# An output gate from the exponential, summed and inverted on VectorE, in a fused mLSTM, gated MLP and attention kernel

## What was changed

ScalarE computes exp(-x) of the gate in place of its sigmoid. VectorE waits for it in the settle step, forms (1 + exp(-x)) times the denominator over 320 columns into Y, and takes the reciprocal of those 320 columns in place of the 8 denominators. GpSimd does one product, Y times T, in place of two. The wait on the gate moves from GpSimd to VectorE.

```diff
-KST, KAY = 3 * (NC - 1) + 1, 2
+KST, KAY = 3 * (NC - 1) + 1, 3
...
-        den, rden = sb("den", [P, H]), sb("rden", [P, 2, H])
+        den = sb("den", [P, H])
...
                 r = c % 2
                 pool.wait_ge(rden_ready, m + 1)
-                pool.tensor_tensor(T[:, r, :, 0:D], T[:, r, :, 0:D], rden[:, r, :].unsqueeze(2).to_broadcast([P, H, D]),
-                                   ALU.mult).then_inc(t_norm, 1)
-                pool.wait_ge(t_norm, m + 1)
-                pool.wait_ge(sig_ready, b + 1)
                 Yc = Y[:, c, :].rearrange("p (h d) -> p h d", h=H)
                 pool.tensor_tensor(Yc, Yc, T[:, r, :, 0:D], ALU.mult).then_inc(y_ready, 1)
...
                 act.wait_ge(o_ld, 16 * b + 16)
-                act.activation(Yf, Yf, ACT.Sigmoid).then_inc(sig_ready, 1)
+                act.activation(Yf, Yf, ACT.Exp, scale=-1.0).then_inc(sig_ready, 1)
...
                 yc.step(V.tensor_tensor(den[:, :], den[:, :], Tr[:, :, D], ALU.max))
                 yc.wait()
-                V.reciprocal(rden[:, r, :], den[:, :]).then_inc(rden_ready, 1)
+                dve.wait_ge(sig_ready, b + 1)
+                Yc = Y[:, c, :].rearrange("p (h d) -> p h d", h=H)
+                yc.step(V.scalar_tensor_tensor(Yc, Yc, 1.0, den[:, :].unsqueeze(2).to_broadcast([P, H, D]), ALU.add, ALU.mult))
+                yc.wait()
+                V.reciprocal(Yc, Yc).then_inc(rden_ready, 1)
                 yc.end()
```

More of the change, by code:

```diff
@@ L325, in build @@
         kw_ready, p_ready, o_full, o_read = sem("kw_ready"), sem("p_ready"), sem("o_full"), sem("o_read")
-        achain, ychain, rden_ready, t_norm, y_ready = sem("achain"), sem("ychain"), sem("rden_ready"), sem("t_norm"), sem("y_ready")
+        achain, ychain, rden_ready, y_ready = sem("achain"), sem("ychain"), sem("rden_ready"), sem("y_ready")
         t_in = sem("t_in")
```

## What the kernel has to compute

```python
for t in range(S):
    ...
    h_tilde = np.einsum('bhde,bhe->bhd', C, qt)
    nq = np.einsum('bhd,bhd->bh', n, qt)[:, :, None]
    denom = np.maximum(np.abs(nq), 1.0)
    o = 1.0 / (1.0 + np.exp(-o_gate[:, :, t]))
    y[:, :, t] = o * h_tilde / denom
...
x = attn_out.transpose(0, 2, 1, 3).reshape(B, S, H * D)   # 320 wide
x = _moe_ref(x=x, **moe_kwargs)      # relu(x @ w_in), norm, spatial product, gate, w_out
return _moe2_ref(x=x, **moe2_kwargs) # top 2 of 4 causal attention experts
```

## Where the time went without the edit

| what | value |
|---|---|
| median of 3 runs | 684.55 us (683.98 to 686.69) |
| the profiled execution's own time, and its span | 682.67 us, 680.8 us |
| granted TensorE clock, mean | 0.98 |
| TensorE busy | 603.7 us, 89% |
| VectorE busy | 311.8 us, 46% |
| GpSimd busy | 283.8 us, 42% |
| ScalarE busy | 230.5 us, 34% |
| chain that ended last, by engine | TensorE 73%, VectorE 13%, ScalarE 6%, issue 3%, DMA 2% |

### One profiled run, no edit

How to read it: one execution, slowest core, us unless ns; L and a number is a source line. 1 busy time by engine, 2 the same in 40 slices (tenths; PEclk the granted TensorE clock), 3 DMA queues, 4 the chain that set the end, 5 groups by cost and what they waited for, 6 DMA issues and landing times.

```text
span 680.8 us, 16183 instructions
## 1 busy us (share of the span) xinstructions
PE 603.7 (89%) x6834; PEld 499.7 (73%) x6834; DVE 311.8 (46%) x735; ACT 230.5 (34%) x508; POOL 283.8 (42%) x383
## 2 busy tenths in 40 slices
PE   0668998999888998999988998999978997999898
PEld 0554677888766777888866777988866777998665
DVE  8552545564436335564336325564326323323451
ACT  2213355111336335111326336211326433123462
POOL 7343674342327334442227424442226424223380
PEclk9999898999989998999979999999989998999999
DMA  7293330233010010333010010330000010000001
GB/s 233 56 278 107 107 98 18 68 83 80 1 59 1 21 40 2 83 83 81 0 59 1 21 39 4 82 81 2 1 1 0 21 39 0 1 1 1 0 2 59
DMA packets 39303, 32.63 MB, mean 48 GB/s; under 512 B 28800, under 2 KB 35584, under 8 KB 39104
## 3 DMA queue, kind: packets, MB, share of 16 engines
q1 hardware_dynamic: 39232, 31.60, 16.4%
HBM read 27.07 MB, written 4.52 MB: 46 GB/s over the span
## 4 chain that ended last, share of the span: by engine, by line
PE 73%; DVE 13%; ACT 6%; issue 3%; DMA 2%; POOL 1%; SPq 1%; ACTq 0%; DVEq 0%
PE tb L944 32%; PE sA L944 25%; PE ob L944 8%; PE sB L944 5%; DVE nmax L877 5%; PE tb L1116 4%; ACT late L717 2%; DMA OT<-in_wout_t 1%; DVE X L784 1%; DVE bst L837 1%; DVE pt L789 1%; ACT pt L662 1%; POOL VK L560 1%; ACT RU L717 1%; ACT outb L724 1%
## 5 line engine op out<-in xcount | busy, mean ns | idle before, releaser
L944 PE MATMUL tb<-w_hi,VK 128*128 128x384 f32 x240 | 71.9, 359 | 5.4 <-POOL VK L560 5.4
L611 POOL TENSOR_SCALAR rr<-rs 128x2 f32<-128x2 f32 x48 | 10.7, 224 | 129.6 <-DVE wins L824 65.4
L944 PEld LDWEIGHTS tb<-w_hi,VK 128*128 128x128 f32 x240 | 45.7, 195 | 7.0 <-issue 5.9
L877 DVE TENSOR_REDUCE nmax<-sA 128x1 f32<-128x640 f32 (+3 forms) x48 | 32.0, 708 | 39.3 <-PE sA L944 39.3
L587 POOL TENSOR_TENSOR rstd<-ve,mhalf 128x1 f32<-128x1 f32 x24 | 13.3, 555 | 85.5 <-DVE ve L846 85.5
L837 DVE BATCH_NORM_STATS2 bst<-pt 128x6 f32<-128x512 f32 x24 | 16.7, 694 | 65.6 <-ACT pt L662 65.6
L944 PE MATMUL sA<-w_hi,VK 128*128 128x384 f32 x144 | 42.9, 356 | 0.8 <-issue 0.8
L944 PE MATMUL tb<-w_lo,VK 128*128 128x384 f32 x120 | 41.6, 347 | 0.0
L602 POOL TENSOR_TENSOR GQ<-RU,GQ 128x384 fp32r<-128x384 f32 x16 | 16.5, 1029 | 46.7 <-ACT GQ L690 46.7
L613 POOL TENSOR_TENSOR rr<-rr,mone 128x2 f32<-128x2 f32 x48 | 34.1, 710 | 4.0
L944 PE MATMUL tb<-wo_sb,OT 128*128 128x320 f32 x96 | 31.9, 456 | 3.4 <-DVE OT L887 1.9
(11 more groups left out here) (215 smaller groups left out, 1638.7 us busy)
## 6 DMA issues: line engine op xcount, KB each, us to landing
qkT<-in_qkT SPq DMA_DIRECT2D x48, 160.0 KB
KVN<-in_kvN SPq DMA_DIRECT2D x24, 320.0 KB, 4.5
Y<-in_oN SPq DMA_DIRECT2D x4, 960.0 KB, 5.1
stage<-in_weights SPq DMA_DIRECT2D x10, 384.0 KB, 6.6
out<-outb SPq DMA_DIRECT2D x24, 160.0 KB, 1.8
late<-in_wcat SPq DMA_DIRECT2D x1, 1158.0 KB, 7.5
RL<-rows_scratch SPq DMA_DIRECT2D x48, 12.0 KB
OT<-in_wout_t SPq DMA_DIRECT2D x1, 768.0 KB, 9.7
```

The costliest lines, as they stand in the source:

```text
L877: V.tensor_reduce(nmax[:, n:n + 1], scores_of(x, e), AX.X, ALU.max, negate=True).then_inc(max_ready, 1)
L944: return nc.tensor.matmul(out, lhsT, rhs, start=start, stop=stop, **kw)
```

## A guess before measuring

TensorE was taken to bound the kernel, busy 603.7 of 680.8 us. The sum was 684.55 + 2.0 for the ramp's first settle + 0.4 for its later settles, about 687.0 us, range 684.3 to 691.0.

## Timing with the edit

Slower: a run takes 1.8% more time than it did.

The changed kernel takes 695.62 us, median of 4 runs (692.36 to 700.02), against 685.62 us, median of 4 runs (683.98 to 686.97), for the kernel before. The medians differ by 10.0 us, a ratio of 1.0146. The ratio on record, estimated from the fast runs (all eight are), is 1.0179 with a 95% interval from 1.0132 to 1.0226. So the kernel is slower, by 10 to 12 us; whether by more than 2% is not settled. The profiled execution after took 696.04 us with a span of 694.2 us; before the span was 680.8 us, so the two traces differ by 13.4 us, more than the medians do.

A forecast was written before the change was run, and what follows sets the result against it.

The forecast's parts named there:

- Half spatial products of some 3 us: Spatial stages: the next batch's gate work lies between half products of some 3 us, leaving VectorE room for a longer settle.
- a VectorE busy for 46%: Whole kernel: VectorE, busy 46%, was said to have room for a longer settle step.
- The forecast's own 2.0 us: Each settle step: 0.5 for add and product, 1.7 for the reciprocal, less 0.2 for the one removed.
- The reciprocal was put at 1.7 us: Settle step: 8-wide reciprocal takes 30 ns over a plain operation, so about 1.2 us more for 320, on plain 0.50 us.
- The ramp: Before about 110 us: the first settle's 2.0 us passes through the next product and loads straight into the end.
- 0.4 for the later settles: Ramp: settles after the first fall beside long weight products, so only 0.4 us is added for them.
- The table loads and GpSimd's product counted as zero: ScalarE loses some 9 us of loads, GpSimd one product in each of 24 settles; both off the chain, zero gain.
- The way to slower that was named: Reciprocal nearer 2.7 us, three later batches' last settles delay closing spatial eviction over 1 us: 691.5 us; slower chance 0.38.

## Review

### Why the prediction was wrong

The forecast was 687.0 us, no change by half a per cent, with a range up to 691.0. The kernel took 695.62 us.

**The main cause.** VectorE takes its work in order, and the new settle step, 2.44 us longer, stands ahead of the next chunk's product of decays and scores, for which TensorE waits. TensorE's waits for that product rose from 2.9 us (3 waits) to 17.4 us (16 waits), and each of the three spatial stages (where the next batch's chunks are laid between spatial matmuls) from 61.0 to 64.85 us, 11.6 us in all. With the same work put behind the product the kernel took 682.51 us against 684.01 us for the kernel before on the same chip, and the waits were 2.2 us.

**"Half spatial products of some 3 us" give VectorE room: this step failed.** The forecast counted the spatial stages at nothing: half products of some 3 us and a VectorE busy for 46% were to leave room for a settle step longer by 2.0 us. A half product is nine matmuls, and nine times their mean of 359 ns make 3.2 us. But the matmuls overlap, and a mean of one is not its share of the time. The chain of waits of the kernel before had the right number all along, nine matmuls in 1.77 us:

```profile
130.78 1.77 PE tb L944 x9
132.55 0.36 PE sA L944 x20
132.91 1.77 PE tb L944 x9
```

With halves of 1.77 us the room is small: before, the product ended at 131.56 and the next decays began at 132.48, 0.92 us later, of which some 0.8 can be used up before TensorE stands. The spatial stages cost 11.6 us. The forecast's own 2.0 us would not have been free either: one more 320-wide reciprocal in the old kernel pushed what follows back by 1.81 us, and each stage became 2.06 us longer. Judging the room by VectorE's busy share made the same error: a mean share says nothing about one deadline.

**The reciprocal was put at 1.7 us and takes 2.153 us.** The step was to add the 30 ns that an 8-wide reciprocal takes more than a plain 8-wide operation, scaled to 320, to the time of a plain wide one. The widths 160 and 320, measured at 1153 and 2153 ns, give 1000 / 160 = 6.25 ns per element, and the line through them meets the 203 ns at 8; the fixed part of the reciprocal is about 153 ns. A plain operation's, worked out the same way from 173 ns at 8 and 0.50 us at 328, is some 165 ns, so 12 ns of the steeper slope were hidden at 8 elements. The error was 0.45 us a step, and there it mattered, since the room was used up: what stands behind the settle step was pushed back by 0.81 us with a reciprocal of 160 more, which cost a stage nothing, by 1.81 us with one of 320 more, which cost it 2.06, and by 2.29 us with the change, which cost it 3.85. The Trainium skill, on its page "VectorE: DVE Perf Modes", section "First, the fixed hardware budget", says that the reciprocal is an iterated division with a repeat count of 8. At that page's VectorE clock of 0.96 GHz an estimate from it is 320 x 8 / 0.96 GHz = 2.67 us; the trace has 2.153, so it agrees that the slope is many cycles per element but not on the number.

**The ramp: the path held as far as the loads, not behind them.** The ramp is the stretch before the first spatial stage. The forecast was that the first settle's extra time passes through the next chunk's product to the loads that hang on it, and from the last of these to TensorE's first weight product: 2.0 us, and 0.4 for the later settles. The product came 2.43 us later and the loads 2.42. But TensorE no longer waited for that load, as it did for 2.98 us before; it came to the weight product 3.2 us later, from the third chunk, where it had stood 2.58 us for the product behind the second settle and 2.92 us for nothing that the profile shows. What these 2.92 us are is open. By the load alone the weight product would have come some 1.9 us later, an estimate from the load's landing at about 50.6 after and 48.7 before. At the end of the ramp 3.8 us were lost, against 2.4 forecast.

**The table loads and GpSimd's product counted as zero: this held.** A kernel with one table load and one GpSimd product a settle step, which takes the reciprocal of the 8 denominators and leaves out the gate's inversion, took 684.4 us against 684.01, a ratio of 0.9998 (0.9954 to 1.0042).

**The way to slower that was named** had the reciprocal near 2.7 us and a delay in the last settle of three batches, 691.5 us. The direction and the stages were right, but the waits stand behind four settles of each stage, up to 1.41 us each and 3.5 us together, and TensorE waits there for the product and not for the closing eviction.

### What to carry to other kernels

Before lengthening a step on an engine that looks half idle, find what stands behind it in that engine's list, who waits for that, and how much room the wait has, from starts and ends in the timeline and not from a mean duration times a count. Measure the push in the same way, as the later start of what follows: here 1.15 us of added work pushed by only 0.81. The cost then begins at a threshold: a push of 0.81 us was free, while pushes of 1.81 and 2.29 us cost 2.06 and 3.85 us in a stage of 61, the second more than in proportion because it overran two more places. If a long operation has no early reader, put it behind the short one that has.

### What the runs showed of the hardware that was not expected

A float32 reciprocal on VectorE costs 6.25 ns per element of a row (worked out from 203, 1153 and 2153 ns at 8, 160 and 320), where the add and product over the same 320 took 0.493 us.

A VectorE operation on two tiles in SBUF can be held for as long as a GpSimd product runs. In the kernel before, an operation on 8 elements, with a median of 173 ns, took 1.71 us at 88.52 and ended at 90.23, 0.04 us after a GpSimd product that had begun just before it:

```profile
88.33 1.86 POOL L540 TENSOR_TENSOR w_lo<-stage,w_hi 128x768 fp32r<-128x768 f32 x1
```

```profile
88.52 1.71 DVE L774 TENSOR_TENSOR den<-den,AR 128x8 f32<-128x8 f32 x1
```

The Trainium skill's page "SBUF — State Buffer", section "SBUF: two separate sides", says that the two engines share a pair of ports, that an operation of either (on VectorE one with two SBUF inputs, for instance) holds it to its end and that the other waits outright; this place agrees with that. It stands in both kernels (1.70 us at 91.70 after). The wide reciprocal was not held so: in the changed kernel none of the 24 ran beside a GpSimd operation, and with the work put behind the product ten did, each between 2152 and 2155 ns all the same. So this hold is not what made the changed kernel slower.
